# The maximum of the keys over the tokens: from turns and a broadcast on TensorE to block turns and quarter copies on VectorE

## The edit

From the second stage on, TensorE does nothing for the maximum. VectorE turns `kmx` within blocks of 32 x 32 into `ktop`, reduces each block row, copies the four quarters of the partitions beside each other onto the first 32, reduces over the four, copies the result back to the other three quarters, and turns it within blocks from a source that repeats each value 32 times. The subtraction reads `ktop` in SBUF in place of `pa` in PSUM. The first stage is as before.

```diff
@@ the order of the work, in halves of a step @@
-        ORDER = ["kmx0", "kmx1", "kmaxT", "kbc", "ksub0", "ksub1", "qmax", "qsub0", "qsub1", "kv", "qT", "kvn",
+        ORDER = ["kmx0", "kmx1", "ktop", "ksub0", "ksub1", "qmax", "qsub0", "qsub1", "kv", "qT", "kvn",
                  "X0", "X1", "X2", "X3", "X4", "ln", "xn", "T0", "T1", "L0", "L1"]
-        HALF = dict(zip(ORDER, (3, 4, 6, 7, 8, 9, 10, 11, 11, 12, 13, 14,
+        HALF = dict(zip(ORDER, (3, 4, 6, 8, 9, 10, 11, 11, 12, 13, 14,
                                 15, 16, 17, 18, 19, 20, 21, 22, 23, 29, 30)))
@@ VectorE @@
+            def all_tops(st):
+                n = [0]
+
+                def then(ins):
+                    n[0] += 1
+                    ins.then_inc(sems["ktop_v"], 1)
+
+                top, NB = ktop[st[1]], D // 32
+
+                kpart, kall = [kmx[st[1]][:, n * NB : (n + 1) * NB] for n in (0, 1)]
+                kquad = kmx[st[1]][0:32, 2 * NB : 6 * NB].rearrange("p (a b) -> p a b", b=NB)
+                need(dve, "kmx_v", st, 4)
+                then(dve.transpose(top[:], kmx[st[1]][:]))
+                need(dve, "ktop_v", st, 1)
+                then(dve.tensor_reduce(kpart, top[:].rearrange("p (b r) -> p b r", r=32), AX.X, ALU.max))
+                need(dve, "ktop_v", st, 2)
+                for a in range(4):
+                    then(dve.tensor_copy(kquad[:, a, :], kpart[32 * a : 32 * a + 32]))
+                need(dve, "ktop_v", st, 6)
+                then(dve.tensor_reduce(kall[0:32], kquad.rearrange("p a b -> p b a"), AX.X, ALU.max))
+                need(dve, "ktop_v", st, 7)
+                for a in range(1, 4):
+                    then(dve.tensor_copy(kall[32 * a : 32 * a + 32], kall[0:32]))
+                need(dve, "ktop_v", st, 10)
+                then(dve.transpose(top[:].rearrange("p (b r) -> p b r", r=32), kall.rearrange("p (b o) -> p b o", o=1).to_broadcast([P, NB, 32])))
+
             def step(s, st):
...
+                if s == "ktop":
+                    all_tops(st)
                 if s in ("ksub0", "ksub1"):
-                    need(dve, "kmax_b", st, 1)
+                    if is_first(st):
+                        need(dve, "kmax_b", st, 1)
+                    else:
+                        need(dve, "ktop_v", st, 11)
                     for t in ((0, 1), (2,) if is_first(st) else (2, 3, 4))[int(s[4])]:
-                        top = pa[1][0 : ROWS[t], :].rearrange("p (h d) -> p h d", h=H)
+                        top = (pa[1] if is_first(st) else ktop[st[1]])[0 : ROWS[t], :].rearrange("p (h d) -> p h d", h=H)
                         dve.tensor_tensor(k_tile(t), k_tile(t), top, ALU.subtract).then_inc(sems["ksub_v"], 1)
...
@@ TensorE, before the sums of keys and values @@
-                    need(pe, "diag_v", st, 1)
```

More of the change, by code:

```diff
@@ L184, in program @@
             ("kmx_v", 4, 4),
+            ("ktop_v", 11, 11),
             ("kmax_v", 1, 1),
@@ L1154, in _ @@
             START = (0, 0)
+            dve.sem_inc(sems["ktop_v"], 11)
             for s in ("kmx0", "kmx1", "kmaxT", "ksub0", "ksub1", "qmax", "qsub0"):
```

## What the kernel has to compute

```python
# q, k, v: 8 batches, 8 heads, 576 tokens, 64 per head, float32
q_s = exp(q - max(q, axis=-1));  q_s /= sum(q_s, axis=-1) + 1e-9
k_s = exp(k - max(k, axis=2));   k_s /= sum(k_s, axis=2) + 1e-9   # over the tokens
kv  = einsum('bhsd,bhse->bhde', k_s, v)
x   = einsum('bhsd,bhde->bhse', q_s, kv)        # heads side by side: 512 wide
xn  = (x - mean) / sqrt(var + 1e-6) * g_ln
y   = x + relu(xn @ w_ch1) @ w_ch2              # 512 -> 2048 -> 512
# then a layer of 4 experts with causal attention and a gate of 2 of 4
```

## Where the time went without the edit

| | |
|---|---|
| median of 3 runs | 1320.1 us |
| profiled execution | 1320.64 us, span 1318.8 us |
| TensorE matmuls busy | 1284.7 us, 97% |
| VectorE busy | 695.2 us, 53% |
| ScalarE busy | 461.6 us, 35% |
| GpSimd busy | 244.8 us, 19% |
| granted TensorE clock, mean | 0.991 of full speed |
| TensorE on the chain that ended last | 90% |

### One profiled run, no edit

How to read it: one execution, slowest core, us unless ns; L and a number is a source line. 1 busy time by engine, 2 the same in 40 slices (tenths; PEclk the granted TensorE clock), 3 DMA queues, 4 the chain that set the end, 5 groups by cost and what they waited for, 6 DMA issues and landing times.

```text
span 1318.8 us, 20156 instructions
## 1 busy us (share of the span) xinstructions
PE 1284.7 (97%) x7498; PEld 1086.4 (82%) x7498; DVE 695.2 (53%) x1799; ACT 461.6 (35%) x1033; POOL 244.8 (19%) x267
## 2 busy tenths in 40 slices
PE   7999999999999999999999999999899999999997
PEld 7878888888888888888888888888798898898875
DVE  4674464464464464463563233115767766776663
ACT  3462121121121121122212111113566666666664
POOL 2541000000000000000000000014554544553231
PEclk8999999999999999999999999999899999999998
DMA  8741621711711712702701402503202102200101
GB/s 172 174 102 54 144 41 32 147 29 37 148 25 37 153 20 70 126 13 72 130 7 37 96 1 64 112 1 84 66 8 73 49 26 72 67 13 32 37 25 49
DMA packets 256703, 87.18 MB, mean 66 GB/s; under 512 B 199520, under 2 KB 244576, under 8 KB 256608
## 3 DMA queue, kind: packets, MB, share of 16 engines
q1 hardware_dynamic: 251920, 84.71, 27.9%
q10 hardware_dynamic: 4688, 1.18, 0.6%
HBM read 49.16 MB, written 19.92 MB: 52 GB/s over the span
## 4 chain that ended last, share of the span: by engine, by line
PE 90%; DVE 4%; ACT 2%; issue 2%; DMA 1%; POOL 1%; ACTq 0%; SPq 0%; DVEq 0%; POOLq 0%
PE hb L1326 30%; PE yb L1406 29%; PE sc L1326 14%; PE ob L1557 4%; PE tb L1539 4%; PE sc L1526 3%; PE pa L1343 3%; PE pa L1334 1%; DVE pt_lo L1290 1%; ACT pt_hi L919 1%; DMA vsb<-in_v_dram 1%; POOL prob L730 1%; DMA ksb<-in_k_dram 1%; PE pa L1355 0%; PE yb L1334 0%
## 5 line engine op out<-in xcount | busy, mean ns | idle before, releaser
L1121 DVE SCALAR_TENSOR_TENSOR hid_lo<-hb,hid_hi 128x512 fp32r<-128x512 f32 x144 | 99.6, 692 | 415.0 <-ACT hid_hi L802 415.0
L802 ACT ACTIVATE hid_hi<-hb 128x512 fp32r<-128x512 f32 x144 | 86.0, 597 | 625.4 <-PE hb L1326 625.4
L1326 PE MATMUL hb<-xn_hi,w_hi 128*128 128x512 f32 x576 | 230.3, 400 | 0.8 <-issue 0.8
L1406 PE MATMUL yb<-hid_hi,w_hi 128*128 128x512 f32 x576 | 227.2, 394 | 0.0
L1326 PE MATMUL hb<-xn_lo,w_hi 128*128 128x512 f32 x576 | 224.5, 390 | 0.0
L1326 PE MATMUL hb<-xn_hi,w_lo 128*128 128x512 f32 x576 | 224.5, 390 | 0.0
L1406 PE MATMUL yb<-hid_hi,w_lo 128*128 128x512 f32 x576 | 224.4, 390 | 0.0
L1406 PE MATMUL yb<-hid_lo,w_hi 128*128 128x512 f32 x576 | 224.0, 389 | 0.0
L1326 PEld LDWEIGHTS hb<-xn_hi,w_hi 128*128 128x128 f32 x576 | 108.2, 188 | 28.3 <-issue 4.7
L1326 PEld LDWEIGHTS hb<-xn_hi,w_lo 128*128 128x128 f32 x576 | 108.1, 188 | 23.1
L1326 PEld LDWEIGHTS hb<-xn_lo,w_hi 128*128 128x128 f32 x576 | 108.1, 188 | 23.0 <-issue 1.7
(11 more groups left out here) (207 smaller groups left out, 2199.3 us busy)
## 6 DMA issues: line engine op xcount, KB each, us to landing
qx<-in_q_dram SPq DMA_DIRECT2D x32, 288.0 KB, 5.3
ksb<-in_k_dram SPq DMA_DIRECT2D x8, 1024.0 KB, 5.6
stage<-in_moe_w_ch_dram SPq DMA_DIRECT2D x16, 512.0 KB, 3.8
xn_lo<-ksb SPq DMA_DIRECT2D x128, 64.0 KB, 2.0
y_scratch<-ysb SPq DMA_DIRECT2D x32, 256.0 KB, 3.0
ysb<-xsb SPq DMA_DIRECT2D x128, 64.0 KB, 2.1
out_dram<-osb SPq DMA_DIRECT2D x32, 256.0 KB, 2.0
y_in<-y_scratch SPq DMA_DIRECT2D x28, 288.0 KB, 3.7
```

The costliest lines, as they stand in the source:

```text
L802: act.activation(HID[f % 2][0][:], hb[f % 2][:], ACT.Relu).then_inc(sems["hhi_a"], 1)
L1121: dve.scalar_tensor_tensor(out=lo[:], in0=hb[f % 2][:], scalar=0.0, in1=plain(hi[:]), op0=ALU.max, op1=ALU.subtract).then_inc(sems["hlo_v" ...
L1326: ins = pe.matmul(dst, l, r, start=(n == 0), stop=(n == len(terms) - 1))
L1406: ins = pe.matmul(yb[j][:], l, r, start=(f == 0 and m == 0 and not first), stop=(f == FT - 1 and m == 2), skip_group_check=True)
```

## On the chip

Run time went down by 0.56%.

| | before | after |
|---|---|---|
| median | 1320.1 us (1318.92 to 1321.67, 5 runs) | 1312.64 us (1309.8 to 1314.51, 5 runs) |
| ratio | | 0.9944, 95% interval 0.993 to 0.9958 |
| profiled execution | 1320.64 us, span 1318.8 us | 1314.51 us, span 1312.7 us |
| TensorE matmuls busy | 1284.7 us | 1277.8 us |
| VectorE busy | 695.2 us | 715.7 us |

The account below looks back on a forecast made before the run. The prediction took TensorE to set the time while one stage's expert layers run beside the next one's attention. Six stages at 1.30 us gave 7.8 us, so 1320.1 - 7.8 = 1312.3 us, range 1309.6 to 1316.0.

Parts of the forecast that it names:

- TensorE is saturated there, and what it loses is gained in full: Second to eighth stage, expert layers beside the next stage's attention: TensorE sets the time; losing turns and broadcast saves 1.30 us each.
- VectorE's new work takes 3.5 us in place of 1.4: Key maxima on VectorE: two turns, a reduction, eight small operations, 3.5 us, fit where it worked 1.4 and waited 4.79 us.
- The way to the slower side: VectorE's turns and partial copies exceed 6 us a stage, TensorE waits about 2 us in seven; near 1325 us; slower: 0.04.
- The second stage counts as nothing: Stage prepared beside the first: new copies may meet GpSimd's weight splitting around 69 to 73 us, hiding TensorE's saving; counted 0.

## Review

### Why the prediction was right

It was forecast: 1312.3 us, 1309.6 to 1316.0, faster. It was measured: 1312.64 us, ratio 0.9944 (0.993 to 0.9958). The main cause of the gain is the room on TensorE. With four turns and a broadcast of the same shapes put back on TensorE, read by nobody, the six stages from the third to the eighth took 594.84 us, as in the kernel before (594.79 us), and the kernel 1322.28 us; without them they take 586.32 us.

- *TensorE is saturated there, and what it loses is gained in full.* Right. The forecast had 1.30 us a stage, 0.44 us for the four turns and 0.86 us for the two passes of the broadcast, from the chain of the longest path. Measured were 1.41 us (8.47 / 6). Of the rest, 0.08 us lies in the groups of twelve around them, which took 2.75 and 2.77 us beside a change of the kind of work and take 2.72 us now. Had one summed the records of the instructions (4 x 272 ns and 2 x 590 ns), it would have been 2.27 us in each of the six stages, and 1306.5 us: records of matmuls overlap, the chain doesn't.
- *VectorE's new work takes 3.5 us in place of 1.4, and fits before VectorE's next piece for the layers, the low part of the hidden values (`hid_lo`).* Right: the eleven new instructions take 3.8 us (165.35 to 169.18), and 1.00 us of idle time is left. With them left out altogether the six stages took 586.76 us against 586.37, so they cost nothing. Two more block turns in front of them, 1.45 us, still cost nothing; six more, 4.47 us, cost 0.70 us a stage, which puts the limit at an estimated 3.8 us beyond the present length. That limit is not set by the next step, but by the product of keys and values three steps on.
- *The way to the slower side: over 6 us of such work in each stage, and TensorE waits about 2 us.* It never came near it, and its price was too high: with six more turns VectorE worked 8.3 us there, and TensorE lost 0.70 us a stage.
- *The second stage counts as nothing, since what TensorE saves there is hidden behind VectorE.* The mechanism was named, its size was off. From the first group into `hb` to the group behind this stage's first token sums it took 51.01 us against 49.92, a loss of 1.09 us. The work of this stretch waits for VectorE, whose way to the product of keys and values (`kv`) became longer. Two of the three copies that bring the result back to the other partitions took 2.08 and 2.33 us beside GpSimd's splitting of weights, in place of 0.17. With the second stage alone done as before, the stretch was 49.94 us. In the changed kernel TensorE's saving is indeed hidden: with the turns and the broadcast put back on TensorE, read by nobody, the stretch was 50.94 us, the same as without them in a second measurement. But it is not hidden in itself: with the new work's small operations and its last turn in PSUM, where they don't wait for GpSimd, the stretch was 48.55 us, 1.4 us below the kernel before.
- The errors nearly cancel, and that is luck: 6 x 0.11 us more gained and 1.09 us more lost make -7.4 us where -7.8 us were forecast, and the medians differ by 7.5 us. That the median came within 0.4 us of the forecast is luck too, since a second measurement of the same kernel gave 1313.56 us.

TensorE's own waits in the second stage's stretch don't add up to the loss, and the reason is its clock. TensorE waited 2.4 us for `hid_lo`, where it had waited 1.5 us for `kv`, and had 1.3 us less to do, which alone would be a gain. But behind the wait its granted clock was 0.50 from 93 to 96 us, the lower of its two levels, and twelve matmuls took 4.43 us in place of 2.72. With GpSimd's first pair of subtractions started later, TensorE waited the same 2.4 us, kept its full clock and then waited 1.4 us more for `kv`; the stretch took 50.99 us all the same. So the low clock filled a wait and cost next to nothing.

What made the copies slow is shown by edits to both sides. When GpSimd's subtractions were made to start after the copies, these took 0.56 us, but the five subtractions from the keys, with both inputs in SBUF, took 6.08 us in place of 3.07, and nothing was gained (50.99 us). With source and destination in PSUM the copies took 0.60 us beside a running GpSimd subtraction, and the subtractions from the keys took 3.06 us once they read the maxima from PSUM. An instruction with a single input in SBUF, the statistics of `xsb`, took its usual 0.69 us inside a pair of GpSimd's subtractions. So it is not a matter of the order of two instructions, but of where their operands lie: VectorE's copies within SBUF and its instructions with two inputs there waited for GpSimd, the others did not. The Trainium skill says it under "Who interferes with whom" on the page "SBUF — State Buffer": a VectorE instruction with two SBUF inputs and a GpSimd instruction that reads SBUF exclude each other, a copy in the mode that uses both ports and GpSimd's instructions exclude each other too, and the one that comes second stands still until the first has ended. The traces agree: the copy that met the pair's first subtraction ended at 70.46 us, in the middle of the 4.76 us of the pair, the next one at 72.82 us with its end.

Two versions beat both kernels: with the new work issued half a step earlier 1308.22 us, ratio 0.9914 (0.99 to 0.9928), and with all of it but its first turn and the query copies written to PSUM 1309.4 us, ratio 0.9916 (0.9903 to 0.9929). By their traces the second gains more where the edits act (47.49 us in the second stage's stretch, against 49.35 and 50.94 for the changed kernel measured again). The two together were not tried. The lower median of the first goes with a higher clock of its executions: set to a mean granted clock of 0.990 by the slope over all executions, 0.7 us for 0.001, an estimate gives 1311.2 us for the first, 1310.1 us for the second and 1312.7 to 1313.0 us for the changed kernel. Why the clock was higher stays open. In the first's trace the part of the kernel that the edit doesn't touch took 625.7 us against 628.4 for the changed kernel measured again, with a granted clock of 0.92 against 0.67 in the window from 1290 to 1300 us.

### What to carry to other kernels

Where TensorE has no gap, a small matmul is worth what the chain shows between its neighbours, not the sum of its records, and work moved to a half idle engine pays as long as the longest way back to TensorE has slack: measure that slack by adding work until it costs. Look for the stages in which the receiving engine has a neighbour, here GpSimd, that it lacks elsewhere; one such stage of seven took 1.1 us of the 8.5 us. There, delaying GpSimd only moved the wait. Putting an operand of VectorE's instructions in PSUM, or issuing them in GpSimd's idle time, took it away from them, and a part of it came back in the next instructions with both inputs in SBUF (4.45 us in place of 3.07), until these had an input in PSUM too (3.06 us). And where TensorE waits, ask which engine's way sets the length of the stretch: in the changed kernel's second stage neither more work on TensorE nor a lower clock changed it.

### What the runs showed of the hardware that was not expected

- VectorE's copies of 32 x 72 from SBUF to PSUM took at most 0.24 us each, also beside a running GpSimd subtraction, and the same copies within SBUF up to 2.34 us. So for these it was enough to move the destination. A block turn that writes PSUM from PSUM took 0.73 us, within SBUF 0.71 us: the place costs almost nothing.
- Both sides can pay for meeting: GpSimd's pair took 5.19 us twice, 5.24 and 5.85 us where VectorE's subtractions with both inputs in SBUF began before the pair or within its first 1.9 us, and 4.7 to 4.8 us in the others.
- In one stretch TensorE's granted clock fell to 0.50 for some three microseconds behind a wait of 2.4 us, in both traces of the changed kernel and in the one with two more turns, and behind a wait of 3.0 us with two of GpSimd's pairs started later. In two other kernels it stayed at 1.00 behind the same wait of 2.4 us. What makes the difference is open.
- The part behind the six stages took 625.7 to 631.1 us over fourteen traces, though its program is the same in all. In the shortest one the window from 1290 to 1300 us had a granted clock of 0.92, in eleven others 0.66 or 0.67. That spread of 5 us is more than most of the effects studied here, and only the stretches of the traces resolve these.
